# Windowed attention ahead of two feed-forward stages: another bank and another order for the first sixteen units

## The edit

The scores of unit 2 go to banks 2 and 3 of `ffn_ps`, and later head units swap sides; `scores_before` names the unit whose exponentials must have been read. The turn of unit 1, in bank 2 of `ffn_ps`, waits for unit 2's exponentials. Seven `keep_busy` products ahead of units 2 and 3 become four ahead of unit 3, and that of unit 13's turn goes. The values of a slot are an event of their own in the plan, placed behind the products with sinks of the tile before; in slot 16 none are issued, and slot 17 issues those of units 12 and 13 behind the turn of unit 14.

```diff
     def head_slot(w):
-        return ("slot", tuple(u if 0 <= u < early else None for u in (w, w - 1, w - HEAD_LAG + 1, w - HEAD_LAG)))
+        return ("slot", tuple(u if 0 <= u < early else None for u in (w, w - 1, w - HEAD_LAG + 1)) + (None,))
...
             if tile(c) > 0 and done == scores_until(c):
                 plan += [("sinks", c), ("x", c)]
                 low_after[(w + 1, early - 1, n_head - 2)[c]] = ("x_rest", c)
+        values_here = {early: (), early + 1: (done - 1, done)}.get(w, (done,))
+        plan += [("values", u) for u in values_here if u >= 0]
         if w in low_after:
             plan.append(low_after[w])
...
         def score_ps(u):
-            return home(u, early)[:, 0:2 * BANK].rearrange("p (h n) -> p h n", h=2)
+            of, at = (ffn_ps, 2) if u == 2 else (home(u if u < 2 or u > early else u + 1, early + 1), 0)
+            return of[:, at * BANK:(at + 2) * BANK].rearrange("p (h n) -> p h n", h=2)
+
+        def scores_before(u):
+            return -1 if u < 3 else u - 3 if u < 5 else u - 2 if u < early else u - 1
...
-                if before(u, early) >= 0:
-                    pe.wait_ge(exp_done, 2 * (before(u, early) + 1))
+                if scores_before(u) >= 0:
+                    pe.wait_ge(exp_done, 2 * (scores_before(u) + 1))
...
-            fills = {2: 6, 3: 1}
+            fills = {3: 4}
...
             def turn(u):
+                if u == 1:
+                    pe.wait_ge(exp_done, 6)
...
-                if 9 <= u < early - 2:
+                if 9 <= u < early - 3:
                     keep_busy(1, turn_ps(u))
...
+                elif what == "values":
+                    values(n)
                 elif what == "slot":
                     if n[0] in fills:
                         keep_busy(fills[n[0]], bank(att_ps, 2))
                     if n[0] is not None:
                         scores(n[0])
-                    if n[2] is not None and n[2] < early:
-                        turn(n[2])
-                        if n[3] is not None:
-                            values(n[3])
-                    else:
-                        if n[3] is not None:
-                            values(n[3])
-                        if n[2] is not None:
-                            turn(n[2])
+                    if n[3] is not None:
+                        values(n[3])
+                    if n[2] is not None:
+                        turn(n[2])
```

## The computation

```python
q, k, v: (2, 8, 768, 64); n_sink, window = 4, 128
keep = is_sink | (0 <= rel < window)           # rel = query - key
scores = where(keep, q @ k.T / sqrt(64), -1e9)
a = exp(scores - max(scores)); a = a / (sum(a) + 1e-9)
x = (a @ v) as (1536, 512)                      # heads side by side
x = (silu(x @ w_gate) * (x @ w_val)) @ w_out    # d_ff 1536
h = x @ w_in2                                   # d_ff 2048
out = (max(h, 0) + alpha * min(h, 0)) @ w_out2
```

## The kernel as it stood

| | us |
|---|---|
| median of 3 runs | 630.73 (630.15 to 630.98) |
| profiled execution, its own time | 630.49 |
| its span in the profile | 628.8 |
| TensorE (PE) busy | 619.8, 99% |
| VectorE (DVE) busy | 407.2, 65% |
| ScalarE (ACT) busy | 244.5, 39% |
| GpSimd (POOL) busy | 453.0, 72% |

### One profiled run, no edit

The page is one execution under the profiler, slowest core; times in us unless marked ns, Lnnn a source line. Parts: engine busy times, 40 slices in busy tenths (PEclk is TensorE's granted clock), DMA queues, the critical chain, the costliest instruction groups (busy, mean ns, idle before and its releaser), DMA issues.

```text
span 628.8 us, 9372 instructions
## 1 busy us (share of the span) xinstructions
PE 619.8 (99%) x3068; PEld 487.5 (78%) x3068; DVE 407.2 (65%) x693; ACT 244.5 (39%) x589; POOL 453.0 (72%) x596
## 2 busy tenths in 40 slices
PE   8999999999999999999999999999999999999997
PEld 4567777777777888888888888887788888888886
DVE  5845656657485956474747474898777567756474
ACT  5744654545545532121313030545544424442150
POOL 4888888877688999898999583799999987810000
PEclk9999999999999999999999999999999999999999
DMA  9173432311222112121212331100222222000004
GB/s 291 39 220 118 152 126 84 128 36 52 83 68 84 34 35 83 51 67 35 68 33 68 100 91 44 51 2 18 67 67 68 69 67 86 16 1 0 2 17 185
DMA packets 29007, 45.67 MB, mean 73 GB/s; under 512 B 2880, under 2 KB 8768, under 8 KB 28960
## 3 DMA queue, kind: packets, MB, share of 16 engines
q1 hardware_dynamic: 28672, 44.81, 22.9%
q10 hardware_dynamic: 288, 0.26, 0.2%
HBM read 41.92 MB, written 3.15 MB: 72 GB/s over the span
## 4 chain that ended last, share of the span: by engine, by line
PE 94%; DVE 3%; ACT 2%; issue 1%; DVEq 0%; ACTq 0%
PE ffn_ps L2036 28%; PE att_ps L2011 23%; PE ffn_ps L1951 15%; PE att_ps L2036 7%; PE ffn_ps L2011 7%; PE att_ps L1894 3%; PE att_ps L1853 3%; PE att_ps L1870 2%; PE att_ps L1951 1%; PE att_ps L1906 1%; ACT scratch L2082 1%; DVE scratch L2399 1%; PE att_ps L2043 1%; PE ffn_ps L1894 1%; PE att_ps L1847 0%
## 5 line engine op out<-in xcount | busy, mean ns | idle before, releaser
L1714 POOL TENSOR_TENSOR w_lo<-raw_weights,w_hi 128x512 fp32r<-128x512 f32 (+1 forms) x126 | 155.5, 1234 | 10.1
L1713 POOL CAST w_hi<-raw_weights 128x512 fp32r<-128x512 f32 (+1 forms) x126 | 80.0, 635 | 29.7 <-PE ffn_ps L2036 17.1
L2399 DVE TENSOR_TENSOR scratch<-ffn_ps,scratch 128x512 f32<-128x512 f32 x108 | 74.0, 687 | 34.7 <-PE ffn_ps L2036 34.2
L1742 POOL TENSOR_TENSOR w_lo<-part_sum,w_hi 128x256 fp32r<-128x256 f32 x80 | 59.9, 748 | 6.4
L1951 PE MATMUL ffn_ps<-x_hi,w_hi 128*128 128x512 f32 x152 | 61.7, 406 | 0.1
L1951 PE MATMUL ffn_ps<-x_hi,w_lo 128*128 128x512 f32 x152 | 59.4, 391 | 0.0
L1951 PE MATMUL ffn_ps<-x_lo,w_hi 128*128 128x512 f32 x152 | 58.7, 389 | 0.0
L2036 PE MATMUL ffn_ps<-h_hi,w_hi 128*128 128x512 f32 x130 | 51.6, 397 | 0.0
L1794 POOL TENSOR_TENSOR scratch<-scratch,inv 128x264 f32<-128x264 f32 (+1 forms) x48 | 30.0, 626 | 29.6 <-DVE inv L2270 29.4
L2036 PE MATMUL ffn_ps<-h_hi,w_lo 128*128 128x512 f32 x130 | 50.7, 390 | 0.0
L2036 PE MATMUL ffn_ps<-h_lo,w_hi 128*128 128x512 f32 x130 | 50.6, 389 | 0.0
(11 more groups left out here) (210 smaller groups left out, 1574.8 us busy)
## 6 DMA issues: line engine op xcount, KB each, us to landing
raw_weights<-pieces SPq DMA_DIRECT2D x122, 256.0 KB, 2.7
k_sb<-kt SPq DMA_DIRECT2D x12, 264.0 KB, 3.2
out<-scratch SPq DMA_DIRECT2D x12, 256.0 KB, 2.1
q_sb<-qt SPq DMA_DIRECT2D x11, 256.0 KB, 3.6
v_sb<-vt SPq DMA_DIRECT2D x10, 256.0 KB, 3.7
v_sb<-vt SPq DMA_DIRECT2D x1, 512.0 KB, 6.5
scratch<-vs SPq DMA_DIRECT2D x1, 384.0 KB, 7.2
q_sb<-qt ACTq DMA_DIRECT2D x2, 128.0 KB, 3.0
```

Of the source, the lines that this page charges most:

```text
L1713: chain(pool.tensor_copy(hi, raw[:, r % n_raw, at]))
L1714: last = pool.tensor_tensor(lo, raw[:, r % n_raw, at], hi.bitcast(F32), ALU.subtract)
L1742: pool.tensor_tensor(lo, s, hi.bitcast(F32), ALU.subtract).then_inc(split_done, 1)
L2399: ins = dve.tensor_tensor(to, back_ps(key), total, ALU.add)
```

## Expected

The head, sixteen attention units before the first feed-forward product at 38.27 us, was taken as the bound, TensorE and VectorE waiting in turn. 0.55 + 0.4 + 0.25 + 0.75 = 1.95 us, 1.8 kept: 628.9 us, range 628.1 to 630.2.

## On the chip

New time over old: 0.9967, so close to no change.

The kernel after takes 628.56 us (median of 7 runs, 628.48 to 628.82), the kernel before 630.71 us (7 runs beside them). The ratio is 0.9967, with a 95% interval of 0.9956 to 0.9979: 2.15 us, or 0.3%, faster.

What follows compares the result with a forecast made beforehand.

Steps and rivals of the forecast that it cites:

- Time won in the head is won at the end: Behind the head TensorE shows 0.6 us of waiting in all, so head gains reach the end one for one.
- The start: Third unit's scores need no bank of the first unit; VectorE masks them after its first reciprocal, at 7.79 us: 0.55 us.
- The sink products: They fill TensorE's waits at 18.83 and 26.74 us; the scores behind them come 0.4 and 0.25 us earlier.
- The tail: Last turn at about 35.45 us instead of 36.22 us; last values and first feed-forward product move up by 0.75 us.
- The slower side: Fewer fillers near 5.65 and 8.30 us idle TensorE, the granted clock falls: about 635 us; chance of slower 0.04.

## Looking back

### Why the prediction was right, and where steps of it were off

The prediction was 628.9 us (628.1 to 630.2), 1.8 us faster; 628.56 us was measured, 2.15 us faster. The main cause of the outcome is that the head, the sixteen attention units ahead of the first feed-forward product, got 2.07 us shorter, and TensorE, hardly waiting behind it, handed that on to the end. That product starts at 36.52 us, against 38.59 us in the kernel with the new score banks alone, which gained nothing and whose head began at the same moment.

- **Time won in the head is won at the end: right, to some tenths.** TensorE had 0.6 us of waits behind the head before and 0.4 us after. The difference is one wait near 92 us, 0.17 us before and none after; it was 0.3 to 0.4 us in four of the six kernels tried.
- **The start, 0.55 us, put down to the third unit's scores needing no bank of the first unit: the cause was named by half, and the term was too small.** With the new banks alone the kernel took 630.76 us, no gain: six filler products then stood ahead of these scores and VectorE waited for them 0.54 us, where it had waited 0.53 us for the bank. With the fillers alone cut no run was faster than 630.67 us, the third unit's masking began as late as before (3.02 us after the first one), and where the granted clock fell the kernel was slower, 631.87 us in the median. The start gains only with both: the third unit's masking then begins 2.40 us after the first one, not 3.03 us. The rows from which the prediction took its 0.5 us give about as much, 0.62 us, when the masking follows the reciprocal of 7.79 us at once instead of at 8.49 us. That masking also lasts 0.17 us and no longer 0.28 us, and so the first spread (VectorE's copy of the first transposed probabilities) comes 0.73 us earlier, 4.81 us after the first masking and not 5.54. With the old fillers put back it is 5.53 us again: VectorE waited 0.26 us for the scores, and the masking, now behind GpSimd's first normalising, lasted 0.56 us. The prediction counted the fillers only as a risk.
- **The sink products, 0.4 + 0.25 us, by filling TensorE's waits for the transposed probabilities: mechanism right, terms mis-sized, and a loss behind them unseen.** With these products moved alone, the scores behind them came 0.60 us earlier the first time and 1.09 us after both. The first move gains what the sink products last on TensorE (0.59 us), and the prediction had taken the idle time of 0.46 and 0.23 us instead. Then 0.46 us of it went in two maskings on VectorE, of 0.90 and 0.88 us in place of 0.43 and 0.58 us (the rest of their length fell in a wait that VectorE had there before), which fell together with GpSimd's normalising. The net of 0.63 us is by luck the 0.65 us predicted. With the weight splits on GpSimd moved out of the way of the changed kernel, the maskings took 0.43 and 0.53 us and the kernel 628.20 us.
- **The tail, 0.75 us, as turns (transposes of the probabilities) and sink products no longer queue behind values that wait for their bank: right.** Alone it moved the first feed-forward product by 0.75 us (38.59 to 37.84), and the kernel took 630.11 us, 0.58 us less than before. The keys of unit 16, which the prediction wanted about 1 us early, were asked for at 30.48 us. With 4.0 us from issue to landing, the median of such loads there, they landed at about 34.5 us by estimate, and the scores at 35.79 us show no wait for them.
- **The slower side, a fall of the granted clock through fewer fillers: a true mechanism that the change does not meet, and its price was too high.** With the fillers alone cut, the clock fell to its lower level, 1.2 GHz, between 11 and 15 us, after idle times of 0.82, 0.38 and 0.96 us. It stayed there for some 3 us, not the 7 us that the prediction had priced, and the kernel was 1.1 us slower, not 4 us. In the changed kernel the idle times there are 0.28, 0.60 and 0.68 us, and the clock stays full. What idle time would be too much was not tried. The Trainium skill, TensorE: Matmul & The Clock Gate, Part 1, says that the throttled clock is the default and that activity releases it; that trace agrees, as the clock fell after the idle times and was full again at 15 us, with TensorE busy without a break from 10.65 us on.

The parts of the head, before anything is lost in the long maskings, are 0.73 (start), 1.09 (sinks) and 0.75 us (tail), together 2.57 us. Three kernels bear this out by their first feed-forward product, each against 38.59 us. With GpSimd moved out of the way it came 2.62 us earlier. In the changed kernel it came 2.07 us earlier, 0.50 us less, as both maskings were long. With the old fillers put back, so without the start, it came 1.86 us earlier, close to 1.09 + 0.75, as both maskings were short. That the changed kernel landed near the forecast is in part luck: the start and the sinks were priced 0.62 us too low together, and 0.50 us was lost where the prediction saw nothing.

The times by themselves would not have shown this. The differences are 0.66 us (old fillers put back), 0.65 us (sinks) and 0.58 us (tail), each is known to about 0.6 us, and by the profiles two thirds of the first lies behind the head. That these are the parts rests on the traces, one profile of each kernel, where the starts differ by hundredths.

### What to carry to other kernels

When a wait on a bank is taken away, look at what stands ahead of the freed work on the same engine: products that only keep the clock up, and cost nothing inside a wait, are on the path the moment the wait goes. Work moved ahead of a wait is worth up to its own duration at the engine behind it, which can be more than the idle time that the row shows. And a gain in one chain changes what coincides on VectorE and GpSimd: look for single operations that suddenly take twice their time. Such a coincidence can turn on hundredths of a microsecond, so a sum of parts measured one by one may hold or fail by it.

### What the runs showed of the hardware that was not expected

- Masking 128x256 with both inputs in SBUF took 0.43 us alone and 0.88 to 0.91 us when GpSimd began a normalising at the same moment. Which of the two is held up changes from kernel to kernel. With the sink products moved alone, both start at 29.44 us and the masking takes 0.90 us, the normalising 0.61 us. With the old fillers put back, both start at 29.44 us again and the masking takes 0.43 us, the normalising 0.90 us.
- The same masking in the second batch's units took up to 1.22 us in the kernel before, and 1.48 us with the new banks alone. The last of these, 87 to 91 us into the span, goes with the one wait of TensorE near 92 us: at 0.43 us (the kernel after, the tail alone, the fillers alone cut) there was none, at 0.50 us (the kernel before) 0.17 us, at 0.65 us 0.32 us, at 0.69 us 0.36 us, at 0.75 us 0.42 us and at 0.78 us (the old fillers put back) 0.44 us. So up to 0.44 us of a profile's span hangs on one operation in a stage that none of these edits touches. The last masking in the kernel after, then with the old fillers put back:

```profile
87.34 0.43 DVE L2253 COPY_PREDICATED att_ps<-first_out,masked_score 128x256 f32<-128x256 int32 x1 [2.76 <-PE att_ps L1854]
```
```profile
87.57 0.78 DVE L2253 COPY_PREDICATED att_ps<-first_out,masked_score 128x256 f32<-128x256 int32 x1 [2.85 <-PE att_ps L1854]
```

- With three of the seven filler products near the start left out and the old banks kept, the granted clock went to 0.50 for a stretch between 11 and 15 us, and the times spread from 630.67 to 633.59 us with the mean clock; those of the changed kernel spread from 628.48 to 628.82 us.
- The first scores start at 4.38 us in each profile, but the four products of unit 0 took 0.90 us in that of the kernel before, 0.77 us with the fillers alone cut and 1.24 us in the others, with the granted clock recorded as full in all. 1.24 us is also what four such products took at a granted clock of 0.50 further on. What sets this was not tried.
